# List table in two VectorE operations, a shorter last routing, and early loads in another order

**Profile.** The page is one execution under the profiler, slowest core; times in us unless marked ns, Lnnn a source line. Parts: engine busy times, 40 slices in busy tenths (PEclk is TensorE's granted clock), DMA queues, the critical chain, the costliest instruction groups (busy, mean ns, idle before and its releaser), DMA issues.

```text
span 1030.4 us, 23297 instructions
## 1 busy us (share of the span) xinstructions
PE 981.4 (95%) x9422; PEld 593.6 (58%) x9422; DVE 542.5 (53%) x1442; ACT 456.6 (44%) x1078; POOL 290.4 (28%) x282
## 2 busy tenths in 40 slices
PE   6779999999999999999999999997999999999996
PEld 4646655565566566656556555554565565565553
DVE  5665454554454455445445422366756757757600
ACT  5556566657657666666666635401111111111120
POOL 1155223433343243343335300001113022122221
PEclk9789999999999999999999999998999999999998
DMA  6761211211211211211210000004314314223220
GB/s 185 218 194 32 58 32 46 65 31 39 73 31 36 70 36 31 63 50 30 61 51 14 30 13 24 1 16 154 131 40 161 130 48 153 110 76 146 82 111 24
DMA packets 51307, 74.47 MB, mean 72 GB/s; under 512 B 27008, under 2 KB 45568, under 8 KB 48768
## 3 DMA queue, kind: packets, MB, share of 16 engines
q1 hardware_dynamic: 43504, 31.98, 11.0%
q0 software_dynamic: 5376, 34.61, 9.2%
q10 hardware_dynamic: 2320, 6.40, 1.8%
HBM read 58.80 MB, written 9.44 MB: 66 GB/s over the span
## 4 chain that ended last, share of the span: by engine, by line
PE 86%; DVE 8%; issue 2%; DMA 2%; ACT 1%; SPq 1%; POOL 1%; DVEq 0%; POOLq 0%; ACTq 0%
PE banks L1465 24%; PE banks L1480 23%; PE banks L1613 10%; PE banks L1623 7%; PE banks L1392 3%; PE banks L1567 3%; PE banks L1512 3%; DVE work L1268 3%; PE banks L1412 2%; PE banks L1387 2%; PE banks L1429 2%; PE banks L1636 2%; PE banks L1370 1%; PE banks L1357 1%; PE banks L1602 1%
## 5 line engine op out<-in xcount | busy, mean ns | idle before, releaser
L1465 PE MATMUL banks<-xT,wi 128*128 128x384 f32 x768 | 274.1, 495 | 2.5 <-DVE g L1026 1.4
L1480 PE MATMUL banks<-wo,g 128*128 128x392 f32 x672 | 245.4, 501 | 0.0
L718 POOL TENSOR_TENSOR work<-work 128x384 f32<-128x384 f32 x112 | 131.8, 1198 | 246.3 <-ACT work L634 235.5
L1465 PEld LDWEIGHTS banks<-xT,wi 128*128 128x128 f32 x768 | 140.4, 190 | 96.4 <-DVE work L1026 5.9
L1480 PEld LDWEIGHTS banks<-wo,g 128*128 128x128 f32 x672 | 121.2, 190 | 74.0
L831 ACT ACTIVATE sp<-banks 128x384 f32<-128x384 f32 x128 | 62.7, 490 | 202.1 <-PE banks L1465 202.1
L1613 PE MATMUL banks<-work 128*128 128x384 f32 x384 | 144.6, 507 | 0.4 <-ACT work L933 0.2
L1026 DVE SCALAR_TENSOR_TENSOR g<-banks,sp 128x384 f32<-128x384 f32 x112 | 62.1, 554 | 144.9 <-ACT sp L835 144.9
L724 POOL TENSOR_TENSOR work<-work 128x384 f32<-128x384 f32 x84 | 84.6, 1021 | 126.1 <-ACT work L641 126.1
L1623 PE MATMUL banks<-work 128*128 128x384 f32 x336 | 118.3, 491 | 0.0
L940 ACT ACTIVATE work<-banks 128x384 f32<-128x384 f32 x64 | 31.4, 490 | 170.6 <-PE banks L1613 170.6
(11 more groups left out here) (172 smaller groups left out, 1020.3 us busy)
## 6 DMA issues: line engine op xcount, KB each, us to landing
work<-in_f SPq DMA_DIRECT2D x64, 72.0 KB, 2.1
work<-in_k SPq DMA_DIRECT2D x64, 72.0 KB, 2.0
work<-in_q SPq DMA_DIRECT2D x64, 72.0 KB, 2.0
work<-in_v SPq DMA_DIRECT2D x32, 144.0 KB, 2.2
x_rows<-x2s SPq DMA_DIRECT2D x7, 576.0 KB, 3.3
xT<-work SPq DMA_DIRECT2D x94, 36.0 KB, 1.9
work<-in_w_outT ACTq DMA_DIRECT2D x1, 3072.0 KB, 12.9
wi<-in_w_in ACTq DMA_DIRECT2D x1, 1536.0 KB, 8.7
```

Source lines behind the costliest of these rows:

```text
L718: ops.tensor_tensor(dst[rows, z, :], src[rows, s, :], expo[rows, (7 * u + e) % EXPO, :], ALU.mult).then_inc(done, 1)
L1465: last = nc.tensor.matmul(h_ps[:, n % 2, 0:TOK], wi[:, kk, ft * P:(ft + 1) * P], xT[:, t % 2, kk, :], start=(kk == 0), stop=(kk == KT - 1))
L1480: last = nc.tensor.matmul(x2_ps[:, m, 0:OW], g[:, n % 4, m * P:(m + 1) * P], wo[:, ft, :], start=(ft == 0), stop=(ft == FT - 1))
```

**Timings so far.**

- median of 3 runs: 1035.52 us (1034.26 to 1035.96)
- profiled execution, its own time: 1032.23 us
- its span: 1030.4 us
- TensorE matmuls (PE) busy: 981.4 us, 95%
- VectorE (DVE) busy: 542.5 us, 53%
- ScalarE (ACT) busy: 456.6 us, 44%
- GpSimd (POOL) busy: 290.4 us, 28%
- TensorE, 30 to 57 us: busy 17.12 us of 27
- TensorE, 75 to 695 us: busy 617.89 us of 620
- TensorE, 980 to 1030 us: busy 40.26 us of 50

**Reference program.**

```python
for t in range(S):                      # attention, per batch and head
    state = f[:, :, t, :, None] * state + np.einsum('bhd,bhe->bhde', k[:, :, t], v[:, :, t])
    y[:, :, t] = np.einsum('bhd,bhde->bhe', q[:, :, t], state)
...
h = x @ w_in                            # 384 -> 2048
g = np.maximum(h, 0.0) + np.log1p(np.exp(-np.abs(h)))
x = g @ w_out                           # 2048 -> 384
...
cap = N // E                            # 3072 tokens, 8 experts, 384 each
order = np.argsort(-(x @ w_gate).flatten())
for idx in order:                       # best (token, expert) pair first
    tok, e = (int(idx) // E, int(idx) % E)
    if assigned[tok] >= 0 or counts[e] >= cap:
        continue
    assigned[tok] = e
    counts[e] += 1
for e in range(E):
    mask = assigned == e
    out[mask] = np.maximum(x[mask] @ w1[e], 0.0) @ w2[e]
```

**Patch.** The 24 comparisons that fill `onelow` become two, each over 12 blocks, with `low` kept in bfloat16. The last expert takes the tokens that are left, so its routing (`route_last`) has no search: it names the expert that isn't full, numbers its tokens and makes the list, at products 16 and 30. The other points from point 4 on come one product later. At the start the third load of logits goes ahead of the loads of keys and queries 1 and of the masks, the first half of w_in is loaded later, w_outT comes in three pieces, and the first half of w_out follows them.

```diff
--- before.py
+++ after.py
@@ -76,8 +76,18 @@
     for n in range(KT if kind == "U" else ST)]
 
 
-POINT_AT = (53, 54, 11, 12, 16, 17, 22, 23, 27, 28, 33, 37, 40, 47)
-UPS_BEFORE_LIST = sum(m == ("U", m[1], KT - 1) for m in UP_DOWN[:POINT_AT[LIST]])
+POINT_AT = (53, 54, 11, 12, 17, 18, 23, 24, 28, 29, 34, 38, 41, 48)
+
+LAST_POINT_AT = {OWN: 16, LIST: 30}
+def ups_before_list(kn):
+
+    at = LAST_POINT_AT[LIST] if kn + 1 == E - 1 else POINT_AT[LIST]
+    return sum(m == ("U", m[1], KT - 1) for m in UP_DOWN[:at])
+
+
+def point_number(kn, j):
+
+    return kn * POINTS + (sorted(LAST_POINT_AT).index(j) if kn == E - 1 else j) + 1
 
 
 
@@ -107,8 +117,8 @@
 
 
 SCALAR_EARLY = order("""
-    log0 wi0 Xa0 Xb0 T0 log1 Xc0 Xa1 KV0 Xb1 log2 Xc1 woT0 Xa2 Y0 T1 KV1 Xb2 log3 Xc2 log4 wo0 T2 Xa3 Y1
-    KV2 Xb3 Xc3 Y2 X24 log5 T3 X34 KV3 X44 Y3 X25 X35""")
+    log0 Xa0 Xb0 T0 log1 Xc0 wi0 Xa1 KV0 Xb1 log2 Xc1 woT0 Xa2 Y0 T1 KV1 woT1 Xb2 log3 Xc2 log4 woT2 T2 Xa3
+    Y1 KV2 wo0 Xb3 Xc3 Y2 T3 X24 log5 KV3 X34 X44 Y3 X25 X35""")
 
 
 VECTOR_EARLY = order("""
@@ -335,7 +345,7 @@
         sel = sb("sel", [P, NC])
         pos = sb("pos", [P, NC])
         high = sb("high", [P, NC])
-        low = sb("low", [P, NC])
+        low = sb("low", [P, NC], BF16)
         where = sb("where", [P, NC, ST], F16)
         tokno = sb("tokno", [P, NC])
         nremT = sb("nremT", [E, 4])
@@ -511,13 +521,13 @@
             load_kq(0)
             load_f(1)
             load_v(0)
+            load_f(2)
             load_kq(1)
             for r in range(2):
                 sp_.dma_start(leafmask[64 * r:64 * r + CK, :],
                               cst[64 * r:64 * r + CK, P + 64 * r:P + 64 * r + CK]).then_inc(s_masks, 16)
                 sp_.dma_start(levmask[64 * r:64 * r + CK, :, :],
                               lmask[64 * r:64 * r + CK, :, HB * r:HB * r + HB]).then_inc(s_masks, 16)
-            load_f(2)
             load_v(1)
             load_kq(2)
             load_v(2)
@@ -888,7 +898,7 @@
                 elif name == "wi":
                     load_wi(nc.scalar, 0)
                 elif name == "woT":
-                    act.dma_start(woT, w_outT.rearrange("(k p) f -> p k f", p=P)).then_inc(s_woT, 16)
+                    act.dma_start(woT[:, u, :], w_outT.rearrange("(k p) f -> p k f", p=P)[:, u, :]).then_inc(s_woT, 16)
                 elif name == "wo":
                     load_wo(nc.scalar, 0)
                 elif name == "log":
@@ -917,7 +927,7 @@
 
             def list_out(kn, slot):
 
-                act.wait_ge(s_rp, kn * POINTS + LIST + 1)
+                act.wait_ge(s_rp, point_number(kn, LIST))
                 if not isinstance(kn, int) or kn:
                     act.wait_ge(s_stored, kn)
                 nc.scalar.activation(idx[:, slot, :], ring[:, 2, 288:288 + ST], ACT.Copy, bias=float(N // 2)).then_inc(s_list, 1)
@@ -934,11 +944,11 @@
                 if kn:
                     rows_of(kn - 1)
                 for ft in range(FT2):
-                    if kn < E - 1 and ft == UPS_BEFORE_LIST:
+                    if kn < E - 1 and ft == ups_before_list(kn):
                         list_out(kn + 1, (kn + 1) % 2)
                     act.wait_ge(s_mh, kn * FT2 + ft + 1)
                     nc.scalar.activation(hid[:, ft, :], h_ps[:, ft % 2, 0:CAP], ACT.Relu).then_inc(s_hr, 1)
-                if kn < E - 1 and UPS_BEFORE_LIST == FT2:
+                if kn < E - 1 and ups_before_list(kn) == FT2:
                     list_out(kn + 1, (kn + 1) % 2)
 
             list_out(0, 0)
@@ -1154,6 +1164,27 @@
             link(nc.vector.tensor_scalar(bits[:, 2:3], bits[:, 1:2], -1.0, float(254 << 23), ALU.mult, ALU.add))
             link(nc.vector.tensor_scalar(weff[:, :], top[:, :], big_all[:, 2:3], None, ALU.mult))
 
+            def list_of_own():
+
+                V = nc.vector
+                link(V.tensor_tensor(pos[:, :], ring[:, 2, 160:160 + NC], tie[:, :], ALU.mult))
+                link(V.tensor_scalar(high[:, :], pos[:, :], float(P), None, ALU.is_gt))
+                link(V.scalar_tensor_tensor(out=high[:, :], in0=pos[:, :], scalar=float(2 * P), in1=high[:, :],
+                                             op0=ALU.is_gt, op1=ALU.add))
+                link(V.scalar_tensor_tensor(out=low[:, :], in0=high[:, :], scalar=-float(P), in1=pos[:, :],
+                                             op0=ALU.mult, op1=ALU.add))
+                for m in range(ST):
+                    note(V.scalar_tensor_tensor(out=where[:, :, m], in0=high[:, :], scalar=float(m),
+                                                in1=tokno[:, :], op0=ALU.is_equal, op1=ALU.mult))
+                half = NC // 2
+                for c in (0, half):
+                    last = V.tensor_tensor(
+                        onelow[:, c:c + half, :], lowno_b[:, :].rearrange("p (o l) -> p o l", o=1).broadcast_to([P, half, P]),
+                        low[:, c:c + half].rearrange("p (c o) -> p c o", o=1).broadcast_to([P, half, P]), ALU.is_equal)
+                    if c == 0:
+                        last.then_inc(s_half, 1)
+                last.then_inc(s_rd, 1)
+
             def route(kn, slot):
 
 
@@ -1165,7 +1196,7 @@
                     ins.then_inc(s_rd, 1)
                     if (kn, point) == (0, 0):
                         note(nc.vector.tensor_scalar(key[:, :, :], logits[:, :, :], big_all[:, 2:3], None, ALU.mult))
-                    dve.wait_ge(s_rp, kn * POINTS + point + 1)
+                    dve.wait_ge(s_rp, point_number(kn, point))
 
                 V = nc.vector
 
@@ -1241,7 +1272,7 @@
                                             op0=ALU.mult, op1=ALU.add))
                 chain(V.scalar_tensor_tensor(out=pen[:, :], in0=es[:, :], scalar=-FAR, in1=pen[:, :],
                                              op0=ALU.mult, op1=ALU.add))
-                dve.wait_ge(s_rp, kn * POINTS + TIES + 1)
+                dve.wait_ge(s_rp, point_number(kn, TIES))
 
                 chain(V.scalar_tensor_tensor(out=sel[:, :], in0=ring[:, 2, 32:32 + NC], scalar=need[:, 0:1],
                                              in1=tie[:, :], op0=ALU.is_le, op1=ALU.mult))
@@ -1253,27 +1284,31 @@
                                      ALU.add).then_inc(s_rd, 1)
                 note(V.scalar_tensor_tensor(out=taken[:, :], in0=sel[:, :], scalar=FAR, in1=taken[:, :],
                                             op0=ALU.mult, op1=ALU.add))
-                dve.wait_ge(s_rp, kn * POINTS + OWN + 1)
-
-                chain(V.tensor_tensor(pos[:, :], ring[:, 2, 160:160 + NC], tie[:, :], ALU.mult))
-                chain(V.tensor_scalar(high[:, :], pos[:, :], float(P), None, ALU.is_gt))
-                chain(V.scalar_tensor_tensor(out=high[:, :], in0=pos[:, :], scalar=float(2 * P), in1=high[:, :],
-                                             op0=ALU.is_gt, op1=ALU.add))
-                chain(V.scalar_tensor_tensor(out=low[:, :], in0=high[:, :], scalar=-float(P), in1=pos[:, :],
-                                             op0=ALU.mult, op1=ALU.add))
-                for m in range(ST):
-                    note(V.scalar_tensor_tensor(out=where[:, :, m], in0=high[:, :], scalar=float(m),
-                                                in1=tokno[:, :], op0=ALU.is_equal, op1=ALU.mult))
-                for c in range(NC):
-                    last = V.tensor_scalar(onelow[:, c, :], lowno_b[:, :], low[:, c:c + 1], None, ALU.is_equal)
-                    if c == NC // 2 - 1:
-                        last.then_inc(s_half, 1)
-                last.then_inc(s_rd, 1)
+                dve.wait_ge(s_rp, point_number(kn, OWN))
+
+                list_of_own()
+
+            def route_last(kn, slot):
+
+                V = nc.vector
+                link(V.scalar_tensor_tensor(out=u8[:, :], in0=pen[:, :], scalar=0.0, in1=rev, op0=ALU.is_ge,
+                                            op1=ALU.mult))
+                link(V.tensor_reduce(full[:, :], u8[:, :], AX.X, ALU.max))
+                dve.wait_ge(s_y, kn)
+                V.tensor_scalar(widx[:, slot:slot + 1], full[:, :], -float(P), wrow, ALU.mult,
+                                ALU.add).then_inc(s_star, 1)
+                link(V.tensor_scalar(high[:, :], taken[:, :], 0.0, None, ALU.is_equal))
+                link(V.scalar_tensor_tensor(out=tie[:, :], in0=asg[:, :], scalar=full[:, 0:1], in1=high[:, :],
+                                            op0=ALU.is_equal, op1=ALU.max))
+                V.tensor_tensor_scan(run[:, 1:NC + 1], ones[:, 0:NC], tie[:, :], 0.0, ALU.mult,
+                                     ALU.add).then_inc(s_rd, 1)
+                dve.wait_ge(s_rp, point_number(kn, OWN))
+                list_of_own()
 
             route(0, 0)
-
-            for kn in range(1, E):
+            for kn in range(1, E - 1):
                 route(kn, kn % 2)
+            route_last(E - 1, (E - 1) % 2)
 
         @block.tensor
         def _(pe):
@@ -1435,7 +1470,7 @@
             def gate_product():
 
 
```

(7 more changed lines are left out.)

**After the run.** Faster: a run takes 0.97% less time than it did.

The kernel after took 1,024.84 us (median of 4 runs, 1,023.65 to 1,026.38) against 1,034.89 us for the kernel before on the same chip: ratio 0.9903, 95% interval 0.9886 to 0.992, so 10.05 us less. In a later measurement the same two kernels took 1,025.5 and 1,033.31 us, ratio 0.9924 (0.9899 to 0.9949), 7.8 us less. The two profiled executions differ by 7.8 us as well: 1,032.23 and 1,024.45 us, spans 1,030.4 and 1,022.6 us. The profiled execution of the kernel before was 2 us faster than the fastest of its timed ones in the first measurement (1,034.23 us), so the traces account for 7.8 us and not for 10.05.

A forecast was written before the change was run, and what follows sets the result against it. The prediction took TensorE to set the time, busy 39.07 of the 40 us of one expert. Its terms, 2.4 + 5.2 + 2.5 = 10.1 us less, gave 1,025.4 us, range 1,021 to 1,029.5.

The forecast's parts named there:

- the list table: Expert stage: two operations replace 24, some 3.5 us for 3.90, gaining about 0.4 us at each of six lists, 2.4 us.
- the last routing: Last expert's routing: five search bursts go, 4.2 us, plus some 0.3 us around them and 0.7 us of list wait, 5.2 us.
- the start: Before the main loop: issuing unit 2's logits some 4.5 us earlier ends TensorE's 3.9 us wait; 2.5 us gain counted.
- the later points: Routing beside the experts: later points give VectorE 0.3 us more per step and cost nothing.
- a next wait: Start, up to the gate product: the next wait in the TensorE-VectorE chain meets part of the gain, leaving 2.5 us.
- The strongest way to a slower kernel: Start: woT pieces landing after 57 us hold gate product and main loop by over 10 us: 1,038 us; slower 0.03.

**Why the prediction came out right, with terms that did not.**

The total was right: 1,025.4 us predicted and 1,024.84 measured, 10.1 us less predicted and 10.05 measured (8.3 to 11.8). The prediction added up 2.4 us for the list table, 5.2 for the last routing and 2.5 for the start, and put the later points at nothing. These terms were not all right, and the traces account for less than their sum: 7.8 us, 6.7 of them between the first product of the main loop and the end.

**The main cause is the last routing without a search.** With it alone the kernel took 1,026.8 us against 1,033.2, ratio 0.9937 (0.9918 to 0.9955). The prediction gave it 5.2 us from five bursts of 24 matmuls at 0.76 to 0.92 us and one wait for the list. It is 6.4 us by the times and 6.6 by the traces, 0.8 in the stretch of the sixth expert and 5.8 in that of the seventh (a stretch runs from the first transposes of one expert to those of the next). The mechanism was right; the size of the rest was too small. TensorE's busy time in the seventh stretch fell by 4.9 us, of which four bursts are 3.4 at the mean of those two values. A part of the remainder lies in the products behind a burst: two take 0.73 us in the chain there and 0.65 us where nothing comes between (1.94 us for six). Products of the expert had not been counted as part of a point's price.

**The list table went as reasoned, and then its gain was mostly given back.** The prediction took the two operations, of 1,536 elements each, at the rate of a comparison of 1,512 elements in 1,734 ns; they took 1,751 ns each, and in the chain the table takes 3.33 us in place of 3.90. The predicted 0.4 us per list was a little low, since consecutive operations overlap: with the table alone each period, the stretch from one expert to the next, was 0.5 us shorter (39.35 for 39.8 us), and the kernel took 1,030.27 us against 1,033.2, ratio 0.9964. But in the kernel after a period is 39.65 us, so only 0.2 us of the 0.5 are left.

**The step that failed is that later points cost nothing.** The prediction weighed them for VectorE alone, which has the time. The last point also starts ScalarE's eviction of the list, GpSimd's gather and its DMA, 8.18 us from the list's product to the rows. With the list at product 47 this fits into TensorE's work up to the next expert's transposes (8.14 us); at product 48 it is 0.3 to 0.4 us too long. In the kernel after TensorE waits for gathered rows seven times, 3.6 us in all: 2.4 us of them at the six gathers behind a late list, and 1.2 at the first, whose list has no late point (0.6 us before, 1.1 with all points back). With all points back at their old products the period was 39.3 us, the stretch from the loop to the end 2.1 us shorter and the time 1,021.9 us (ratio 0.9891). With only the tie, the numbering and the list late the period was 40.0 us: in one period, 0.65 us longer than its like, TensorE was idle for 0.38 us more and busy for 0.27 us more (39.08 for 38.81). Why late search points then bring the period down to 39.65 us is open. The kernels with late and with early points were not timed together, and their intervals overlap, so the 2.1 us rest on traces: the period repeated at 39.65 us in two executions of the kernel after, and with the table alone, at the old points, it was 39.35.

**The start was mis-sized at 2.5 us.** Alone it took 1,033.4 us against 1,033.2, ratio 1.0003 (0.9989 to 1.0017). The wait for unit 2's logits did end, as predicted. The wait that met the gain was 4.5 us for unit 3's logits: issued from 15.5 us on (15.9 before), they took up to 6.8 us to land where they had taken at most 2.6. The first half of w_in is now issued at 12.30 us and not at 6.12, and the DMA engines are full from 16 to 24 us (shares 1.04 and 1.06); that this is the cause is read from the overlap and was not tested by a run. The prediction saw that a next wait would take a part, and not that it would take nearly all. The strongest way to a slower kernel that it named, late pieces of woT holding up the gate product, did not happen: that product began at 56.87 us (57.09 before).

**What stays open.** In five traces with the new start the main loop began at 59.34 to 62.13 us, in three with the old one at 61.73 to 62.38. Up to 1 us of gain may lie there (means 60.99 and 62.05), but the timed run with the start alone doesn't show it. Nor is it settled whether the change is worth 10.05 or 7.8 us: both were measured, with intervals that overlap (ratios 0.9886 to 0.9920 and 0.9899 to 0.9949). The parts seen in traces, 6.6 us for the last routing, about 1 for the list with its late gather and 0 to 1 for the start, speak for the smaller. So it was partly luck that the sum of 10.1 us came close: a cost that was left out and a start rated too high offset a last routing rated too low.

**What to carry to other kernels.**

When a step is moved later to give one engine more time, follow what else hangs on its result: here a list one product (0.32 us) later turned a gather that just fitted into a wait of 0.3 to 0.7 us at six experts. On an engine that is busy 98% of the time, work that was taken out altogether paid in full and a bit more (6.6 us for the last search, counted at 5.2), while a shorter wait paid only up to the next one. Moving a large load out of the way of small ones moved the crowd here: look at which loads fall into its new place.

**What was not expected of the hardware.**

- A burst of 24 small bfloat16 matmuls between products in float32 cost more than its own 0.76 to 0.92 us: the two products behind it took 0.73 us in the chain in place of 0.65.
- 24 VectorE operations of 128 elements, each 247 ns from its start to its end, took 3.90 us in the chain, 0.16 us apiece, as they overlap; two of 1,536 elements, 1,751 ns each, took 3.33 us. That is 1.27 and 1.08 ns an element, so merging 24 operations into two brought only 0.57 us.
- The gate product of 24 matmuls took 4.77 us in the kernel before (mean granted clock 0.59 of full speed from 57 to 62 us, nearer to the lower of the two levels, 1.2 GHz, than to 2.4) and 3.83 us in the kernel after (0.70 from 56 to 61 us), where TensorE had been busy for 16.41 of the 20 us from 30 to 50 us and not 13.87. That busy time doesn't explain it by itself: with only the tie, the numbering and the list late the same product took 4.14 us after 13.66 us of busy time in those 20, and with the start alone 4.78 us after 12.85.
